# In each slot of a fused attention and two-layer feed-forward kernel: TensorE's attention work behind the down product, and VectorE's low half in front of its attention work

### Which function is being tuned?

```python
for t in range(S):                                   # attention
    state = alpha[:, :, t, :, None] * state + np.einsum('bhd,bhe->bhde', k[:, :, t], v[:, :, t])
    y[:, :, t] = np.einsum('bhd,bhde->bhe', q[:, :, t], state)
x = np.ascontiguousarray(y.transpose(0, 2, 1, 3)).reshape(B * S, H * D)

h = x @ w_in1                                        # first block
x = np.where(h >= 1, h, np.where(h <= -1, 0.0, (h + 1) ** 2 / 4)) @ w_out1

h = x @ w_in2                                        # second block
out = (h * np.clip(h + 3.0, 0.0, 6.0) / 6.0) @ w_out2
```

### What does the change do?

On TensorE the down product of a slot is issued in front of its attention work and no longer behind it. On VectorE the order in a slot becomes join, levels (the new function `far`), low half, and then states, keep, block ends, rows and key ends, where the low half was behind them all. Rows 6 and 7 move from slot 5 to slot 6, row 8 from 6 to 7, row 10 stays in slot 9, row 11 moves from 9 to 10, row 9 stays in 8; the block ends move from behind row 8 in slot 6 to slot 7 in front of it. GpSimd's work that hangs on rows 7 and 11 follows their slots. ScalarE's order is as it was.

```diff
--- before.py
+++ after.py
@@ -46,7 +46,7 @@
 def block_slots(u):
 
     first = 0 if u != -1 else 1
-    return {first: (0, 1), 2: (2,), 3 if u != -1 else 4: (3,), 5: (4, 5, 6, 7), 6: (8,), 8: (9,), 9: (10, 11)}
+    return {first: (0, 1), 2: (2,), 3 if u != -1 else 4: (3,), 5: (4, 5), 6: (6, 7), 7: (8,), 8: (9,), 9: (10,), 10: (11,)}
 
 
 def gated_attention_ffn(nc, q, k, v, alpha, w_in1, w_out1, w_in2, w_out2, out):
@@ -529,9 +529,9 @@
                         up(i)
                 if u >= 0:
                     up(u * FS + s + LAG)
-                attention(u, s)
                 if u >= 0:
                     down(u * FS + s)
+                attention(u, s)
             for s in range(L2, LAST):
                 if s + LAG < LAST:
                     up(s + LAG)
@@ -767,19 +767,22 @@
                 dve.wait_ge(s_w2hi, j + 1)
                 nc.vector.tensor_tensor(lo, src, hi.bitcast(F32), ALU.subtract).then_inc(s_w2, 1)
 
+            def far(u, s):
+                a = u + 1
+                if unit_ok(a) and s < 12 and s % 3 == 0:
+                    levels(PAIRS * a + s // 3)
+
             def attention(u, s):
                 a, b = u + 1, u + 2
                 n = PAIRS * a + s // 3
-                if unit_ok(a) and s < 12 and s % 3 == 0:
-                    levels(n)
                 if unit_ok(a) and s < 12 and s % 3 == 1:
                     states(n)
                     keep(n)
                 if unit_ok(b):
+                    if s == 7:
+                        block_ends(b)
                     for i in block_slots(u).get(s, ()):
                         row(b, i)
-                    if s == 6:
-                        block_ends(b)
                     if s == 10:
                         key_ends(b)
 
@@ -843,11 +846,12 @@
                         g_low(i)
                 if u >= 0:
                     join(u * FS + s + LAG)
+                far(u, s)
+                if u >= 0:
+                    g_low(u * FS + s + LAG)
                 attention(u, s)
                 if (u, s) in W_SPLIT:
                     w_low(W_SPLIT[u, s])
-                if u >= 0:
-                    g_low(u * FS + s + LAG)
                 if u >= 0 and s == FS - 1:
                     finish(u)
                 if u == UNITS - 1:
```

### What did one profiled run look like?

How to read it: one execution, slowest core, us unless ns; L and a number is a source line. 1 busy time by engine, 2 the same in 40 slices (tenths; PEclk the granted TensorE clock), 3 DMA queues, 4 the chain that set the end, 5 groups by cost and what they waited for, 6 DMA issues and landing times.

```text
span 1072.1 us, 24088 instructions
## 1 busy us (share of the span) xinstructions
PE 950.6 (89%) x9864; PEld 926.6 (86%) x9864; DVE 608.0 (57%) x1223; ACT 419.0 (39%) x801; POOL 247.0 (23%) x296
## 2 busy tenths in 40 slices
PE   0025788999999999999999999999999999999998
PEld 0024687989989989899899999999999999999998
DVE  5638568687685895868855466533433343434343
ACT  1101434535444454454454554333333333333332
POOL 5233532242322432324220143210101010101000
PEclk9999899999999999999999999999999999999999
DMA  8573761824527338354252224000000000000000
GB/s 191 139 139 59 170 116 35 187 56 118 106 57 162 60 82 156 60 133 88 48 125 58 58 67 125 1 1 24 23 1 23 1 23 1 23 1 23 1 23 23
DMA packets 164910, 74.62 MB, mean 70 GB/s; under 512 B 132864, under 2 KB 150976, under 8 KB 164800
## 3 DMA queue, kind: packets, MB, share of 16 engines
q1 hardware_dynamic: 154576, 57.15, 23.9%
q10 hardware_dynamic: 10224, 15.93, 6.6%
HBM read 51.12 MB, written 20.74 MB: 67 GB/s over the span
## 4 chain that ended last, share of the span: by engine, by line
PE 57%; DVE 3%; issue 1%; ACT 1%; ACTq 0%; DVEq 0%
PE acc_ps L481 9%; PE h_ps L481 9%; PE h_ps L483 9%; PE acc_ps L483 9%; PE h_ps L482 9%; PE acc_ps L482 9%; PE at_ps L442 1%; DVE prod L682 1%; PE at_ps L400 1%; PE at_ps L431 1%; DVE sS L686 1%; PE at_ps L412 0%; ACT g L623 0%; PE at_ps L383 0%; ACT g L626 0%
## 5 line engine op out<-in xcount | busy, mean ns | idle before, releaser
L790 DVE SCALAR_TENSOR_TENSOR h_ps<-g,h_ps 128x384 f32<-128x384 f32 x256 | 143.5, 560 | 274.5 <-ACT g L628 169.1
L543 ACT ACTIVATE g_hi<-h_ps 128x384 fp32r<-128x384 f32 x256 | 125.5, 490 | 133.5 <-DVE h_ps L790 133.0
L481 PE MATMUL h_ps<-x_hi,wa_hi 128*128 128x384 f32 x384 | 132.2, 344 | 20.3 <-DVE g_lo L796 20.2
L628 ACT ACTIVATE g<-h_ps,half_bias 128x384 f32<-128x384 f32 x128 | 74.5, 582 | 179.6 <-PE h_ps L483 179.6
L481 PE MATMUL acc_ps<-g_hi,wb_hi 128*128 128x384 f32 x384 | 136.0, 354 | 1.0 <-DVE x_mid L819 1.0
L623 ACT ACTIVATE g<-h_ps,half_bias 128x384 f32<-128x384 f32 x128 | 74.3, 581 | 148.5 <-PE h_ps L483 135.4
L483 PE MATMUL h_ps<-x_hi,wa_lo 128*128 128x384 f32 x384 | 130.4, 340 | 0.0
L482 PE MATMUL h_ps<-x_lo,wa_hi 128*128 128x384 f32 x384 | 130.3, 339 | 0.0
L483 PE MATMUL acc_ps<-g_hi,wb_lo 128*128 128x384 f32 x384 | 129.5, 337 | 0.8 <-issue 0.8
L482 PE MATMUL acc_ps<-g_lo,wb_hi 128*128 128x384 f32 x384 | 129.1, 336 | 0.0
L481 PE MATMUL acc_ps<-wa_hi,g_hi 128*128 128x384 f32 x384 | 128.7, 335 | 0.0
(11 more groups left out here) (105 smaller groups left out, 1705.8 us busy)
## 6 DMA issues: line engine op xcount, KB each, us to landing
pT<-d_p SPq DMA_DIRECT2D x32, 168.0 KB, 2.8
x_mid<-in_q ACTq DMA_DIRECT2D x32, 144.0 KB, 4.5
d_q<-x_mid SPq DMA_DIRECT2D x16, 288.0 KB, 2.5
d_k<-x_mid SPq DMA_DIRECT2D x16, 288.0 KB, 3.6
d_e<-prod SPq DMA_DIRECT2D x16, 288.0 KB, 3.3
tm<-d_q SPq DMA_DIRECT2D x64, 72.0 KB, 2.6
tm<-d_k SPq DMA_DIRECT2D x64, 72.0 KB, 2.6
kS<-d_e SPq DMA_DIRECT2D x64, 72.0 KB, 3.1
```

The costliest lines, as they stand in the source:

```text
L481: nc.tensor.matmul(out_ap, hi_l, hi_r, start=start, stop=False, skip_group_check=True)
L543: return nc.scalar.activation(dst, src, ACT.Copy, **kw)
L628: nc.scalar.activation(g[:, s % 2, :], h_ps[:, s % 2, 0:U], ACT.Relu, bias=half_bias[:, 1:2], scale=1.0).then_inc(s_sq, 1)
L790: nc.vector.scalar_tensor_tensor(full, g[:, s % 2, :], ops[0], full, ops[1], ops[2]).then_inc(s_g, 1)
```

### How fast was the old version?

| | |
|---|---|
| time, median of 3 runs | 1076.19 us (1070.86 to 1076.41) |
| profiled execution: its time, its span | 1073.86 us, 1072.1 us |
| PE busy | 950.6 us (89%) |
| PEld busy | 926.6 us (86%) |
| DVE busy | 608.0 us (57%) |
| ACT busy | 419.0 us (39%) |
| POOL busy | 247.0 us (23%) |
| DVE busy between 350 and 400 us | 43.36 of 50 us |
| DVE busy from 700 us to the end | 143.06 of 372 us |
| chain that ended last, by engine | PE 57%, DVE 3%, ACT 1% |
| join on DVE (L790), high half on ACT (L543), low half on DVE (L796), one | 560, 490, 551 ns |
| x_mid in place, on POOL (L911), 128x768, one | 1823 ns |

### What did the forecast say?

The prediction took TensorE as all but full, so its waits for the low half decide: 6 x (6 - 2.5) = 21 us more, less perhaps 5 us, on the old kernel's time gave 1091 us, range 1077 to 1101 us.

### Faster or slower?

Change in run time: +6.6%.

The changed kernel takes 1146.0 us (median of 4 runs, 1143.4 to 1149.2) beside 1075.9 us before: a ratio of 1.066, 95% interval 1.062 to 1.071. It was forecast at 1091 us. The profiled execution has a span of 1144.4 us, 72.3 us more than the 1072.1 us before.

What follows compares the result with a forecast made beforehand.

Steps and rivals of the forecast that it cites:

- a late high half would make TensorE wait in slots 10 and 13: Units' slots 7 and 10: ScalarE's high half, behind copies awaiting attention 1.56 us later, delays VectorE; TensorE waits about 3 us twice.
- Two steps on the way: Slot 7 on VectorE: low half ends 8.5 us into the slot, the next one 16.1 us from that slot's start.
- The sum of the low-half waits in a unit: TensorE's waits for VectorE's low half: 6 us in each of six units, where some 2.5 us stood before.
- only the waits would cost: Six units with spread rows: new low-half waits less old ones, 6 x (6 - 2.5) = 21 us more.
- the 15.9 us that the forecast divided by six: TensorE's old low-half waits between 150 and 560 us, some 2.5 us a unit, which the change takes away.
- the start would give back 5 us: Earlier attention in the start, with fewer short stalls inside the attention, perhaps takes 5 us off the added waits.
- The key ends: Slot 10 on VectorE: about 1 us of wait for GpSimd's product (1.8 us, half hidden), then key ends of 1.35 us.

### Why the direction was right and the size wrong

**The main cause.** The kernel went from 1075.9 to 1146.0 us because VectorE's low half now stands directly behind the join, where it must wait for ScalarE's high half, and the attention work and rows that used to fill that wait stand behind it. VectorE idled 133.2 us in front of its low halves instead of 42.0 us, the same work reached the later joins late, and TensorE waited for them: in units 1 to 5 (208.9 to 557.0 us before, 231.0 to 628.5 us after) for 37.0 us instead of 10.6. Behind such waits TensorE's clock fell, too, so that of the 72.3 us of longer span 46.3 are idle time and 26.0 are slower matmuls. The early low half alone, put into the old kernel, cost 26 us (1101.0 beside 1074.4 us); with the spread rows it was 43 us (1118.3), and with TensorE's new order as well the 70 us of the change. TensorE's order alone cost 14 us (1089.2). So VectorE's early low half costs by itself and so does TensorE's order, though the two together, with the rows in their old slots, cost 34 us (1109.8 us), less than 26 and 14. The spread rows are what makes the parts add up to more: they cost 17 us in TensorE's old order and 36 us in the new one.

**That a late high half would make TensorE wait in slots 10 and 13: right.** The forecast said that ScalarE's copies of the attention's values, in front of the high half, would wait for an attention that the down product now delays, and that states, keep, block ends and rows behind the low half would make VectorE miss slots 10 and 13 by about 3 us each. In the unit that ends at 470.2 us TensorE waited 3.16 and 3.90 us there. Two steps on the way came close as well: in slot 7 the low half was forecast to end 8.5 us into the slot and ended after 8.9, the next one was forecast at 16.1 and came at 16.3 (TensorE's slot began at 420.74 us). The sum of the low-half waits in a unit was forecast at 6 us and was 7.1 to 8.2. With the copies moved behind the high half the changed kernel took 1113.6 us: 32 of the 70 us. With the rows in their old slots the same move gave only 9 us (1109.8 to 1100.9). But the attention that comes later by TensorE's new order, which the forecast started from, is the smaller part: with TensorE's old order in the changed kernel 43 of the 70 us stayed (1118.3 us). Nor is it the copies alone: with them behind the high half, 38 us stayed, and VectorE still idled 75.2 us in front of 128 low halves, nearly all of it ScalarE's 0.49 us for the high half, which nothing on VectorE filled any more.

**That only the waits would cost: wrong, and this is the larger miss.** The forecast's sum was 6 us of new wait less 2.5 us of old in each of six units, 21 us, less 5 us in the start: 16 us on 1076, which makes 1092 us, where 1091 was given. For units 1 to 5 that is 17.5 us, and they grew by 49.4 us. Of the 32 us that the sum lacks there, 9 are the wait itself, which grew by 26.4 us, 5.3 and not 3.5 in a unit: the new waits were 7.4 us in a unit and not 6, and the old ones 2.1 and not 2.5, as the 15.9 us that the forecast divided by six held 5.4 us from before unit 1. Some 4 us are other waits, most of them for the copy out of acc_ps (below), and 18.6 us are TensorE taking longer for the same 4725 matmul records, a term that the forecast put at nothing: 351.9 instead of 333.3 us busy, at a granted clock of 0.94 instead of 1.00. The clock falls to 0.50, its lower level of 1.2 GHz, behind stretches in which TensorE did little. The same nine-matmul up product of slot 10 shows both outcomes: behind a wait of 3.16 us its matmuls came 0.17 us apart at a granted clock of 1.00, and in the next unit, behind a wait of 2.98 us, 0.32 us apart:

```profile
514.84 0.69 PE L481 MATMUL h_ps<-x_hi,wa_hi 128*128 128x384 f32 x1 [2.98 <-DVE g_lo L799]
515.33 0.52 PE L482 MATMUL h_ps<-x_lo,wa_hi 128*128 128x384 f32 x1
515.65 0.52 PE L483 MATMUL h_ps<-x_hi,wa_lo 128*128 128x384 f32 x1
515.97 0.52 PE L481 MATMUL h_ps<-x_hi,wa_hi 128*128 128x384 f32 x1
```

The stretch from 515 to 520 us has a granted clock of 0.50. The Trainium skill, "TensorE: Matmul & The Clock Gate", in its "Part 1: The HAM clock gate", says that the gate sets the array's clock by how busy TensorE has been lately and that it has two levels. By that rule a new wait can cost twice, once as idle time and once as slower matmuls, and the trace agrees: in the kernel before, units 1 to 5 kept 1.00 although TensorE waited there too, 1.7 us at most at once. No term of the forecast held this. Over the whole span 26.0 of the 72.3 us are longer busy time.

**That the start would give back 5 us: wrong.** The end of unit 0 came 22.1 us later, not earlier; TensorE's order alone, put into the old kernel, moved it from 208.9 to 208.0 us, so that order by itself gave 0.9 us there. VectorE's early low half alone moved it to 215.3 us; the changed kernel has it at 231.0 us and, with the rows in their old slots, at 218.1 us, so 13 us of the delay hang on the spread rows. One way is this. Row 11 now stands in slot 10 of unit -1, so GpSimd's product that hangs on it ended at 116.21 us instead of 110.21 us. ScalarE's loads of the next alpha wait for that product, and ScalarE's queue stood behind them:

```profile
116.24 2.32 ACTq L222 DMA_DIRECT2D ba<-in_alpha  x4
118.61 0.99 ACT L543 ACTIVATE x_mid<-at_ps 48x384 f32<-48x384 f32 x2 [5.52 <-issue]
```

Before, these copies were at 114.19 us; the first wait of TensorE for a low half ended at 130.16 us instead of 124.93 us. Then in unit 0 the weights' low halves stand at the end of VectorE's queue of a slot, behind all that is late, and TensorE waited 12.6 us for them, which it did not do at all in the kernel before:

```profile
189.41 0.51 PE L481 MATMUL h_ps<-x_hi,wa_hi 128*128 128x384 f32 x1 [4.93 <-DVE wa_lo L763]
...
210.79 0.66 PE L481 MATMUL acc_ps<-g_hi,wb_hi 128*128 128x384 f32 x1 [7.71 <-DVE wb_lo L763]
```

From 208 to 220 us the granted clock was 0.50, so this stretch was charged twice as well.

**The key ends: their wait was right, their own length was not.** For slot 10 the forecast took 1 us of wait for GpSimd's product and 1.35 us for the key ends. In the unit that ends at 470.2 us the wait was 1.04 us, but the key ends took 2.03 us, beside two GpSimd products; the wait of TensorE behind them was 3.90 us instead of the 3 us forecast.

**What was not seen at all.** In each unit TensorE waits 0.8 to 0.9 us in front of the first down product for VectorE's copy out of acc_ps, since the attention no longer lies between. And in the old kernel with VectorE's early low half alone (1101.0 us) the waits for the low half really shrink (10.6 to 4.4 us), but the attention product then waits 10.0 us for the levels. The wait moved from one consumer of VectorE to another, and 13.6 of the 22.3 us that this kernel lost in units 1 to 5 came by the clock.

**What stays open.** The spread rows were not tried in the old VectorE order, and neither was the changed kernel with only VectorE's low half put back, so what the early low half costs beside the two other parts is not measured. Nothing was run that keeps TensorE busy through the waits, either, so the clock's share is read from busy times and not from a run that removes it alone.

### What carries over to other kernels?

When a step waits for an answer from another engine, the work that stands between question and answer is not in its way but fills the wait; moving the step forward bares the wait and pushes that work onto the next step. Before moving anything, follow the answering engine's own queue: here ScalarE's copies stood in front of the high half and hung on the very work that TensorE's new order delayed. And where TensorE is nearly full, price each new microsecond of wait with the clock too: here 30.8 us of new idle time in five units came with 18.6 us of slower matmuls.

### What did the runs show of the hardware?

- The granted clock does not follow the length of a single wait. It stayed at 1.00 behind one of 3.16 us and was 0.50 behind one of 2.98 us; with the early low half alone it fell to 0.50 behind a wait of 2.15 us and one of 1.49 us with some attention matmuls between them.
- A VectorE product over 128x1152 with two SBUF inputs took 1.35 us in the kernel before (at 330.17 us, with GpSimd busy for its first 0.13 us only) and 2.03 us beside GpSimd products, and GpSimd's 128x384 product beside it took 2.12 us instead of 1.0. It is not always both: in the start of the kernel before the same pair, from 111.06 us on, took 1.35 us on VectorE and 2.30 us on GpSimd. The changed kernel's GpSimd at that time:

```profile
449.80 1.82 POOL L915 TENSOR_TENSOR x_mid<-x_mid,ba 128x768 f32<-128x768 f32 x1 [6.75 <-DVE prod L682]
451.56 1.00 POOL L919 TENSOR_TENSOR x_mid<-x_mid,dd 128x384 f32<-128x384 f32 x1
452.52 2.12 POOL L945 TENSOR_TENSOR x_lo<-x_mid,x_hi 128x384 fp32r<-128x384 f32 x1
```

  The Trainium skill, "GPSIMD Engine Reference", in the section Specifications, says that GpSimd shares its SBUF interfaces with VectorE and that VectorE instructions with two SBUF inputs contend with it; the two durations agree with that.
